# Loads of the first layer put at other steps of the load queue, and a signal of its own for the last tile's first total

## The diff under test

In SyncE's queue the loads of q, k, v and alpha under parts 1 to 10 stand at other steps. The steps j = 2 and 6, where a piece of weight sums is stored and the next one loaded, have none of them any more. q of a block is now issued in the part that uses it, at its step 0 or 3. GpSimd's gain of the even block moves from j = 1 to j = 2. In the tail, the copy of the last tile's Q1 waits for the product of Q2 (its neighbour in the same accumulator bank) and not for Q7.

```diff
@@ -208,6 +208,7 @@
         gb_lo_ready, gt_lo_ready = sem("gb_lo_ready"), sem("gt_lo_ready")
         totals_ready, mixed_down_done = sem("totals_ready"), sem("mixed_down_done")
         final_added, final_copied, q1_copied = sem("final_added"), sem("final_copied"), sem("q1_copied")
+        last_bank_done = sem("last_bank_done")
 
         blk = ctx.enter_context(nc.Block())
 
@@ -377,25 +378,24 @@
                     if j == 7:
                         load_q(n)
                 else:
-                    n = 2 * part + 4
-                    if part > 1 and n <= BLOCKS:
-                        if j == 0:
-                            load_k(n - 1)
-                        if j == 1:
-                            load_q(n - 1)
-                        if j == 3:
-                            load_v(n - 2)
-                    if j == 5 and n <= BLOCKS:
-                        load_v(n - 1)
+                    n = 2 * part + 2
                     if n < BLOCKS:
-                        if j == 2:
-                            load_alpha(n)
+                        if j == 0 and part > 1:
+                            load_q(n)
+                        if j == 1 and part > 1:
+                            load_k(n + 1)
+                            load_v(n)
+                        if j == 3 and part > 1:
+                            load_q(n + 1)
+                        if j == 5:
+                            load_v(n + 1)
+                    if n + 2 < BLOCKS:
                         if j == 4:
-                            load_alpha(n + 1)
-                        if j == 6:
-                            load_k(n)
+                            load_alpha(n + 2)
+                        if j == 5:
+                            load_alpha(n + 3)
                         if j == 7:
-                            load_q(n)
+                            load_k(n + 2)
                 if G % STEPS == 2 and G > STEPS:
                     store_x2(G // STEPS - 1)
                 if G == 8:
@@ -500,7 +500,7 @@
                 if part and n < BLOCKS:
                     if j == 0:
                         decay_step(n)
-                    if j == 1:
+                    if j == 2:
                         gain_step(n)
                     if j == 3:
                         decay_step(n + 1)
@@ -614,7 +614,10 @@
                 nc.scalar.activation(g_mixed(p, True)[:, 4:8], g_mix, ACT.Copy).then_inc(gt_hi_ready, 1)
 
             def q1_step(u):
-                act.wait_ge(totals_ready, 2 * u + 1)
+                if u == TILES - 1:
+                    act.wait_ge(last_bank_done, 1)
+                else:
+                    act.wait_ge(totals_ready, 2 * u + 1)
                 if u:
                     act.wait_ge(final_added, 7 * u)
                 nc.scalar.activation(final[:, 2], total(Q1), ACT.Copy).then_inc(q1_copied, 1)
@@ -1140,7 +1143,7 @@
                 moving = (g_mixed(p, True), g_mixed(p, False))
                 pe.wait_ge(gb_lo_ready, p + 1)
                 product(total(Q1), weights, V11, moving, GB11, False, True)
-                product(total(Q2), weights, V12, moving, GB21, False, True)
+                product(total(Q2), weights, V12, moving, GB21, False, True).then_inc(last_bank_done, 1)
                 product(total(Q3), weights, S4, moving, GB22, False, True)
                 pe.wait_ge(gt_lo_ready, 2 * (p + 1))
                 product(total(Q6), weights, S2, moving, GT2, False, True)
```

## The computation

```python
for t in range(S):                      # B, H, S, D = 4, 8, 768, 48
    state = alpha[:, :, t, :, None] * state + einsum('bhd,bhe->bhde', k[:, :, t], v[:, :, t])
    y[:, :, t] = einsum('bhd,bhde->bhe', q[:, :, t], state)
x = y.transpose(0, 2, 1, 3).reshape(B * S, H * D)          # 3072 x 384
h = x @ w_in                                               # 384 x 2048
g = where(h >= 1, h, where(h <= -1, 0, (h + 1) ** 2 / 4))
x = g @ w_out                                              # 2048 x 384
h = x @ w2_in
out = maximum(0.01 * h, h) @ w2_out
```

## Where the time went without the edit

| | before |
| --- | --- |
| median of 3 runs (lowest, highest) | 867.04 us (866.01, 867.55) |
| the profiled execution: its time, span | 864.28 us, 862.6 us |
| busy: TensorE, VectorE, ScalarE, GpSimd | 98%, 70%, 50%, 33% |
| TensorE's waits as listed, sum of eight | 10.3 us |
| SyncE's queue, longest in total | 159.6 us (store of x2, on ScalarE), 156.6 us (alpha, on VectorE) |
| granted TensorE clock, mean | 0.995 |
| landing times: store of a weight piece, its load, q, k, v | 6.1, 6.0, 3.5, 3.6, 5.0 us |

### One profiled run, no edit

One profiled execution on the slowest core, in us unless ns is written; L12 is line 12 of the kernel. 1 busy time (PEld: TensorE's weight loads), 2 busy tenths in 40 slices (PEclk: granted clock), 3 DMA queues, 4 the chain that ended last, 5 costly groups with the idle time before them and its releaser, 6 DMA issues.

```text
span 862.6 us, 21876 instructions
## 1 busy us (share of the span) xinstructions
PE 847.9 (98%) x9008; PEld 838.0 (97%) x9008; DVE 604.7 (70%) x1011; ACT 433.4 (50%) x790; POOL 283.6 (33%) x263
## 2 busy tenths in 40 slices
PE   8799999999999999999999999999999999999998
PEld 7799999999999999999999999999999999999997
DVE  8957575666767584857463568788788777787865
ACT  4533333343433343433333467666667666676664
POOL 4766273645555454737342420000000000000000
PEclk9899999999999999999999999999999999999999
DMA  9512343434444434423141596554555555544531
GB/s 331 205 60 75 123 142 123 142 135 158 158 147 156 155 125 148 141 106 136 42 149 57 197 421 227 189 194 165 202 202 185 176 185 184 193 162 166 202 111 38
DMA packets 33507, 138.31 MB, mean 160 GB/s; under 512 B 3712, under 2 KB 3840, under 8 KB 24192
## 3 DMA queue, kind: packets, MB, share of 16 engines
q1 hardware_dynamic: 25200, 70.59, 23.1%
q0 software_dynamic: 8064, 66.06, 21.3%
q10 hardware_dynamic: 144, 0.26, 0.1%
HBM read 108.59 MB, written 28.31 MB: 159 GB/s over the span
## 4 chain that ended last, share of the span: by engine, by line
PE 95%; DVE 3%; issue 1%; ACT 0%; DVEq 0%
PE acc L1062 23%; PE hid L1051 22%; PE att L1091 21%; PE acc L1091 11%; PE hid L1091 9%; PE att L1253 4%; PE att L1227 2%; PE att L1240 1%; DVE w L811 1%; DVE att_all L738 1%; PE att L1208 1%; PE acc L1208 0%; PE acc L1227 0%; DVE att_all L771 0%; DVE hid L801 0%
## 5 line engine op out<-in xcount | busy, mean ns | idle before, releaser
L1051 PE MATMUL hid<-x_all,w 128*128 128x256 f32 x1728 | 216.2, 279 | 3.5 <-issue 1.6
L1062 PE MATMUL acc<-g_all,w 128*128 128x256 f32 x1728 | 216.4, 279 | 0.0
L1051 PEld LDWEIGHTS hid<-x_all,w 128*128 128x128 f32 x1728 | 204.5, 188 | 8.1 <-issue 6.8
L1062 PEld LDWEIGHTS acc<-g_all,w 128*128 128x128 f32 x1728 | 206.7, 189 | 0.0
L456 POOL TENSOR_TENSOR g_all<-act_all,g_all 128x512 fp32r<-128x512 f32 x96 | 129.9, 1353 | 202.2 <-ACT g_all L541 202.2
L801 DVE TENSOR_TENSOR hid<-hid,act_all 128x512 f32<-128x512 f32 x96 | 66.7, 695 | 119.6 <-ACT act_all L534 119.6
L1091 PE MATMUL att<-xm_all,wi_ab 128*128 128x256 f32 x1056 | 145.5, 276 | 0.0
L1091 PEld LDWEIGHTS att<-xm_all,wi_ab 128*128 128x128 f32 x1056 | 131.5, 188 | 0.0
L534 ACT ACTIVATE act_all<-hid,half_bias 128x512 f32<-128x512 f32 x96 | 66.0, 687 | 120.2 <-PE hid L1051 120.2
L541 ACT ACTIVATE g_all<-act_all 128x512 fp32r<-128x512 f32 x96 | 60.6, 632 | 116.8 <-DVE act_all L806 116.8
L597 ACT ACTIVATE g_in_all<-g_in_all 128x256 f32<-128x256 f32 x144 | 60.2, 418 | 83.4 <-DVE g_in_all L954 54.1
(11 more groups left out here) (109 smaller groups left out, 1135.8 us busy)
## 6 DMA issues: line engine op xcount, KB each, us to landing
wi_ab<-mixed_weights POOLq DMA_DIRECT2D x32, 1152.0 KB, 5.4
mixed_weights<-raw_all SPq DMA_DIRECT2D x16, 1152.0 KB, 6.1
wi_c<-mixed_weights POOLq DMA_DIRECT2D x16, 1152.0 KB, 5.4
raw_all<-w_dram SPq DMA_DIRECT2D x32, 384.0 KB, 6.0
att_all<-alpha_dram SPq DMA_DIRECT2D x24, 258.5 KB, 2.6
att_all<-k_dram SPq DMA_DIRECT2D x24, 256.0 KB, 3.6
att_all<-q_dram SPq DMA_DIRECT2D x24, 256.0 KB, 3.5
att_all<-v_dram SPq DMA_DIRECT2D x24, 256.0 KB, 5.0
```

The costliest lines, as they stand in the source:

```text
L1051: last = nc.tensor.matmul(hid[:, G % 2, sub * PT:(sub + 1) * PT], wt[:, f, sub * P:(sub + 1) * P], x[:, part % 2, f, :], start=(f == 0 and ...
L1062: last = nc.tensor.matmul(down_out[:, o * PT:(o + 1) * PT], wt[:, sub, o * P:(o + 1) * P], g[:, G % GB, sub * PT:(sub + 1) * PT], start=(j ...
```

## On the chip

The kernel now needs 1.8% more time.

The changed kernel takes 882.15 us, median of six executions (878.85 to 884.47). The ratio to the kernel before is 1.0175, with a 95% interval of 1.0155 to 1.0195: slower by 1.75%, where 866.7 us was forecast. The kernel before also has executions at 883.00 and 883.67 us beside its four at 866 to 868, and the ratio leaves those two out.

The account below looks back on a forecast made before the run. The prediction took TensorE to bound the kernel wherever the loads move. It counted 0 us for the loads and GpSimd's later gain and 0.3 us saved in the tail: 867.04 - 0.3 = 866.7 us, range 865.5 to 868.1.

Parts of the forecast that it names:

- 18 matmuls up, 18 down, 2.04 us each: One hidden step on TensorE, from the chain of waits: claimed to take about 4.1 us.
- 0 us for the loads: Parts 1 to 10: q, k, v land in 3.5 to 5 us, one step or more ahead of their reader; 0 us.
- the first two slices: Start of the profile, idle about 0.2 and 0.3 of 21.6 us: claimed to hold TensorE's eight listed waits, 10.3 us together.
- The tail: End of the kernel: Q1's earlier copy starts VectorE's sums about 0.45 us sooner; ScalarE's store then lies last, end 0.3 us earlier.
- The strongest way to the other side: Odd block's q behind 1,152 KB store and 384 KB load, activations 0.5 us late in nine parts: 871.2 us; slower, chance 0.11.
- one step of 4.1 us or more: The lead claimed for every block of q, k and v over its reader after the loads move.
- The range, 865.5 to 868.1 us,: Span of whole-kernel times given around the forecast of 866.7 us.

## Looking back

### Why the prediction was wrong

The main cause: TensorE runs its stream of 256-column matmuls at one of two paces, 113.3 or 117.8 ns from one start to the next, at the same granted clock of 1.00. The whole second layer keeps the pace that it inherits from the last attention group of the first. In all six timed executions of the changed kernel the times fit the slow one. In its profiled execution, TensorE started 3,059 matmuls from 480 to 840 us, where the kernel before started 3,179. From the last attention group to the last product that cost 415.7 - 400.1 = 15.6 us, and the two spans differ by 14.5. How it gets there: TensorE, at the fast pace, has to wait for a product of GpSimd in the middle of an attention group, and some of these waits leave it at the slow pace.

- **"18 matmuls up, 18 down, 2.04 us each", and so 0 us for the loads.** This is the step that failed. The prediction took the time of a matmul as a constant and looked only for waits. The chain of the kernel before had both values side by side, though: groups of eighteen take 2.04 us in most parts and 2.12 us behind each part's transposes and from 421 to 455 us. I had read those rows and did not ask what made the difference, nor whether a kernel could be caught in it.
- **Moved loads are worth 0 us, since every block still arrives ahead of its reader.** No wait of TensorE for a load appeared, so to that extent the premise held. The conclusion did not, because timing reaches TensorE by another way. A part's attention begins with a group of matmuls called scores, for an even and then an odd block, and those of the odd block need GpSimd's product of q and the scan (its gain). In the middle parts (120 to 370 us) at the fast pace that gain ends 0.77 us or more after the scores of the even block begin, and TensorE stops for 0.02 to 0.6 us. At the slow pace it ends 0.38 us after they begin or earlier, and nothing stops. In the six traces with the gain in its old place, 33 groups of scores waited like this, and 9 of them left the stream at the slow pace. Three of the 9 passed it on to the next part, one in each of the three traces whose second layer began slow. Past 245 us no stretch that came slow to the scores ever left them fast (14 cases). So the fast pace is at risk in each part and the slow one keeps itself. The last two parts have no transposes, and so the pace that reaches the last attention group is the opposite of the one that leaves it: that group turned slow into fast in the five traces with a fast second layer, and fast into slow in the three others.
- **What shows that this wait is the way in.** With the gain of the odd block placed ahead of GpSimd's low half of the activations of step 3, about 1.3 us earlier, none of these scores waited, and the changed kernel took 860.5 to 862.1 us in all four executions, where it had taken 878.9 to 884.5 in six of six. With one product in each tile of the changed kernel's second layer done in 128-column halves, the slow pace ended in the profiled execution at the first of those breaks, at 541 us, and the nine times were 863.8 to 873.2 us.
- **What the moved loads do to it.** They do not create the slow pace: the kernel before took 881.5 to 886.2 us in 14 of 37 executions, and with the gain alone moved it was 5 of 11. They seem to raise its share: with the loads moved and the odd block's gain in its old place it was 9 of 10, with the loads unmoved 21 of 58. Why is not settled. In the traces, 6 of 18 waiting groups turned slow with the loads moved and 3 of 15 without, which is too few to tell, and waits of nearly the same length (0.02 us) went both ways.
- **A second way in.** With the loads unmoved, TensorE also stops inside a step for no wait that the profile shows. At two such stops, of 0.75 and 0.46 us, the pace turned from fast to slow. Scores that did not wait led it back after 68 and 24 us, so neither reached the second layer.
- **The loads also bring a gain that I had missed.** In the first steps behind an attention group the kernel before shows three of these stops ("issue"), 1.6 us together, the longest 0.8 us. They lie between 97 and 182 us, where the prediction, which put all of TensorE's waits into the first two slices, had none. With the loads moved they are gone. With the early gain in both kernels, where no execution took over 867 us, the whole change is worth 4.7 us (861.46 against 866.16 us). The two profiled executions of these kernels differ by 2.3 (861.71 against 864.05 us); where the rest lies stays open. The times above 878 us point the same way: the six of the changed kernel have a median of 882.15 us, the 14 such ones of the kernel before 884.1.
- **The tail: an earlier copy of the last tile's Q1 is worth 0.3 us.** Right. VectorE's sums start 0.5 us sooner against the products (0.91 in place of 1.41 us after the last group of products in the accumulator bank begins). The span ends 3.9 us after the last product in place of 4.2, because ScalarE's own store then lies last.
- **The strongest way to the other side: q late behind the store and the load of the weight sums, 871.2 us.** Its first half is real and its price is not. With the gain placed early it waited for q three times, 6.5 us together and up to 2.6 us, and that kernel was the fastest of all. At the gain's old place the wait cannot be seen, but by this the q of such a block comes about 0.9 us ahead of its reader (200.95 against 201.84 us in the two traces), not one step of 4.1 us or more as the prediction had it.
- **The range, 865.5 to 868.1 us,** was drawn from three executions that agreed within 0.2%. The kernel's times have two peaks 17 us apart. Three executions that agree do not show a peak they missed.

One page of the Trainium skill bears on TensorE's figures. "TensorE: Matmul & The Clock Gate", section "Back-to-back issue gap", gives 262 cycles for 256 columns (109 ns at 2.4 GHz) as the gap of isolated matmuls, and says that in a stream of weight loads and matmuls the spacing is set by both. The traces have 113.3 and 117.8 ns, both above that gap, and no run shows which of the two sets them. The section also says that at large widths a stream stays below the isolated gap; at 256 columns the traces show the opposite. That the same stream can hold two spacings is not on the page.

### What to carry to other kernels

When TensorE is busy all the time, count matmuls per microsecond, not only waits. Two groups of equal work with different lengths in the chain are a question to settle before a change is priced. If a long uniform stream inherits its pace from whatever broke it last, as here, try a short break of another width near its start, or keep short waits out of the groups before it. And time a kernel often enough to see a second peak before judging a change of a per cent.

### What the hardware showed that I had not expected

- One stream, the same instructions, granted clock 1.00 throughout: 113.3 or 117.8 ns a matmul, stable for 415 us.
- Groups of other shapes act on the pace in a regular way. In eight traces, past 75 us, the eight transposes of a part turned fast into slow 48 times of 48. The groups of the remaining small attention matmuls (`kv` and `mix`, or `mix` alone) turned fast into slow 17 times of 17 and slow into fast 46 times of 46, where a stream without a stop followed. Scores that did not wait kept the fast pace 25 times of 25. Six matmuls of 128 columns turned slow into fast once and kept fast five times.
- A stop of 0.02 us in TensorE (2.008 in place of 1.985 us of scores) stood at the head of the chain that ended in 15.6 us.
